# First of 32 steps of a fused attention and MLP kernel: other order, other sharing of ScalarE and VectorE, products of ones at the start

**Profiler page.** The page is one execution under the profiler, slowest core; times in us unless marked ns, Lnnn a source line. Parts: engine busy times, 40 slices in busy tenths (PEclk is TensorE's granted clock), DMA queues, the critical chain, the costliest instruction groups (busy, mean ns, idle before and its releaser), DMA issues.

```text
span 1139.0 us, 31522 instructions
## 1 busy us (share of the span) xinstructions
PE 1125.6 (99%) x12940; PEld 1117.1 (98%) x12940; DVE 916.5 (80%) x1101; ACT 721.9 (63%) x733; POOL 123.4 (11%) x79
## 2 busy tenths in 40 slices
PE   6999999999999999999999999999999999999998
PEld 5999999999999999999999999999999999999998
DVE  8889787778877788877888777888778887778834
ACT  6777665566566666665665666666656666666663
POOL 2100111110111101111001111011110011110111
PEclk9999999999999999999999999999999999999999
DMA  9412324333234243343332442433433334424121
GB/s 254 92 54 64 83 91 118 90 91 105 75 106 117 71 110 80 89 117 87 94 97 77 111 117 67 115 78 91 117 82 99 84 87 115 117 64 116 36 58 29
DMA packets 97416, 106.73 MB, mean 94 GB/s; under 512 B 7186, under 2 KB 77729, under 8 KB 97389
## 3 DMA queue, kind: packets, MB, share of 16 engines
q1 hardware_dynamic: 94437, 103.61, 34.9%
q0 software_dynamic: 2512, 2.26, 1.3%
q10 hardware_dynamic: 440, 0.47, 0.2%
HBM read 70.63 MB, written 35.39 MB: 93 GB/s over the span
## 4 chain that ended last, share of the span: by engine, by line
PE 95%; DVE 0%; issue 0%; DVEq 0%
PE hp L991 45%; PE op L1028 35%; PE op L1035 16%; DVE scratch L774 0%; DVE g_lo L736 0%; DVE scratch L770 0%; DVE attn_b L668 0%; DVE wo L699 0%; PE hp L1001 0%; PE hp L894 0%; PE hp L900 0%; DVE scratch L667 0%; DVEq L767 0%
## 5 line engine op out<-in xcount | busy, mean ns | idle before, releaser
L1028 PE MATMUL op<-wo,g_hi 64*128 64x384 f32 x4096 | 600.9, 356 | 0.4 <-DVE g_lo L736 0.3
L1035 PE MATMUL op<-wo,g_lo 64*128 64x192 f32 x4096 | 585.1, 247 | 0.0
L457 ACT ACTIVATE scratch<-hp 128x1024 f32<-128x1024 f32 x255 | 256.6, 1019 | 375.7 <-PE hp L991 374.3
L1035 PEld LDWEIGHTS op<-wo,g_lo 64*128 64x128 f32 x4096 | 493.9, 188 | 0.3
L1028 PEld LDWEIGHTS op<-wo,g_hi 64*128 64x128 f32 x4096 | 486.7, 184 | 1.4 <-issue 0.4
L736 DVE TENSOR_TENSOR g_lo<-scratch,g_hi 128x1024 fp32r<-128x1024 f32 x255 | 324.3, 1272 | 188.8 <-ACT g_hi L468 182.6
L991 PE MATMUL hp<-xT1s,w_hi 64*128 64x512 f32 x2048 | 345.8, 390 | 0.6 <-ACT xT1s L435 0.4
L461 ACT ACTIVATE scratch<-scratch 128x1024 f32<-128x1024 f32 x255 | 270.1, 1059 | 6.1
L991 PE MATMUL hp<-xT1s,w_lo 64*128 64x512 f32 x1024 | 227.7, 391 | 0.0
L991 PEld LDWEIGHTS hp<-xT1s,w_hi 64*128 64x128 f32 x2048 | 223.7, 184 | 4.0 <-PE hp L991 0.9
L649 DVE TENSOR_TENSOR tap<-x_in,w_soft 128x768 f32<-128x768 f32 x186 | 177.5, 955 | 3.2
(11 more groups left out here) (68 smaller groups left out, 270.7 us busy)
## 6 DMA issues: line engine op xcount, KB each, us to landing
x_in<-in_x SPq DMA_DIRECT2D x30, 960.0 KB, 4.9
x_bounce<-x_parts SPq DMA_DIRECT2D x116, 192.0 KB, 3.6
xT1s<-x_bounce SPq DMA_DIRECT2D x29, 512.0 KB, 3.8
xT2s<-x_bounce SPq DMA_DIRECT2D x58, 256.0 KB, 4.9
out<-scratch SPq DMA_DIRECT2D x124, 96.0 KB, 1.8
w_in<-in_weight_gen SPq DMA_DIRECT2D x32, 112.0 KB, 2.0
wo_raw<-in_moe_w_out SPq DMA_DIRECT2D x4, 384.0 KB, 6.8
wo_sums<-in_moe_w_out POOLq DMA_DIRECT2D x4, 384.0 KB, 7.8
```

What stands on the lines that cost most here:

```text
L457: nc.scalar.activation(r[:, b, :], hp[:, PAIR * b:PAIR * (b + 1), :], ACT.Relu).then_inc(relu_done, 1)
L1028: nc.tensor.matmul(op[:, t, 0:2 * D], g_hi[rows[h], g % 2, j, t * P:(t + 1) * P], wo[rows[h], k, :, :].rearrange("p a d -> p (a d)"), star ...
L1035: mm = nc.tensor.matmul(op[:, t, 0:D], g_lo[rows[h], g % 2, j, t * P:(t + 1) * P], wo[rows[h], k, 0, :], start=False, stop=(k == FT - 1 an ...
```

**Timings so far.**

- time, median of 3: 1141.14 us (1140.88 to 1141.27)
- profiled execution: its time / its span: 1140.76 us / 1139.0 us
- PE busy: 1125.6 us, 99% of the span
- PEld busy: 1117.1 us, 98%
- DVE busy: 916.5 us, 80%
- ACT busy: 721.9 us, 63%
- chain that ended last: PE 95% of the span
- granted TensorE clock: 1.00 in every stretch read
- 119.2 to 154.1 us, a stretch of later steps: PE 34.90 of 34.90 us, DVE 28.59, ACT 21.98
- 15 to 45 us, most of the first step: PE 29.85 of 30.00 us, DVE 27.72, ACT 26.99

**Task.**

```python
def _attn_ref(x, weight_gen):
    w = np.exp(weight_gen - np.max(weight_gen, axis=-1, keepdims=True))
    w = w / (np.sum(w, axis=-1, keepdims=True) + 1e-09)
    x_pad = np.concatenate([np.zeros((B, pad, D)), x], axis=1)
    idx = np.arange(S)[:, None] + np.arange(K)[None, :]
    x_unf = x_pad[:, idx, :].reshape(B, S, K, H, group)
    return np.einsum('bshk,bskhg->bshg', w, x_unf).reshape(B, S, D)

def _moe_ref(x, w_in, w_out, s, b):
    h = x @ w_in
    r = np.maximum(h, 0.0)
    g = s * (r * r) + b
    return g @ w_out

def reference(...):
    x = _attn_ref(x, weight_gen).reshape(B * S, D)
    return _moe_ref(x, w_in, w_out, s, b)
```

**Patch.**

- TensorE starts with 14 pairs of matmuls on a tile of ones, whose result is not used; GpSimd writes the ones first.
- In the opening, VectorE does tokens 1 to 3 of tap 5 before it waits for the halo of `x`, and only two of the four tokens of tap 0; ScalarE does the other two as 16 small activations, one for each token and head, before it rounds the first weights.
- The first product of group 0 takes its passes in another order with waits set per pass, and VectorE applies the relu to the second bank of the first pair, ScalarE to the first bank.
- Pairs 1 and 3 are rounded by VectorE instead of ScalarE; in the second step VectorE rounds pair 0.
- The second product of group 0 is done in two halves: all tokens with the first two tiles, then all with the other two.
- The low part of the last group of `w_out` is no longer a subtraction on VectorE; ScalarE writes the negated high part and GpSimd adds `w_out` to it by an accumulating DMA, placed ahead of the two DMAs that fold the sums of `w_out`.

```diff
...
     EPS = 1e-9
-    DVE_TOK = STEP - 1
+    ACT_TOK = 2
+    WARM_UP = 14
     assert B * S == P * TOK and S % TOK == 0 and TOK % (2 * STEP) == 0 and FT == NG * GROUP
...
 
+            nc.gpsimd.memset(ones[:, :], 1.0).then_inc(ones_ready, 1)
             for q in range(PAIR):
...
                 pool.wait_ge(pool_zeroed, q + 1)
-            nc.gpsimd.memset(ones[:, :], 1.0).then_inc(pool_step, 1)
-            pool.wait_ge(pool_step, 1)
+            pool.wait_ge(ones_ready, 1)
             nc.gpsimd.affine_select(out=ident[:, :], in_=ones[:, :], compare_op=ALU.is_equal, fill=0.0,
...
                 tiles = slice(g * GROUP, (g + 1) * GROUP)
-                pool.wait_ge(wo_neg_ready, 1)
-                pool.dma_start(wo[:, tiles, 1, :], w_out_tiles[:, tiles, :], accum_op=ALU.add).then_inc(wo_lo_added, FETCH)
+                pool.wait_ge(wo_neg_ready, g - 1)
+                pool.dma_start(wo[:, tiles, 1, :], w_out_tiles[:, tiles, :], accum_op=ALU.add).then_inc(wo_lo_added[g - 2], FETCH)
 
...
             sum_wo(3)
+            add_wo_to_lo(3)
             fold_sums(NG, 2)
...
                 exp_weights(1)
-                relu(0, 0, True)
+                act.wait_ge(h_ready, 1)
+                nc.scalar.activation(r[:, 0, 0:N], hp[:, 0, :], ACT.Relu).then_inc(relu_done, 1)
+                relu(0, 1, True)
+                act.wait_ge(second_bank_relu_done, 1)
                 square(0, 0)
-                relu(0, 1, True)
                 square(0, 1)
-                hi_of_odd_g(1)
                 hi_of_w1(2)
...
                 relu(0, 3, True)
+                hi_of_wo(1)
                 hi_of_w1(3)
                 square(0, 3)
-                hi_of_odd_g(3)
                 hi_of_wo(2)
...
                 hi_of_wo(3)
+                neg_of_wo(3)
                 act.wait_ge(sb_loaded, 2 * FETCH)
...
                     exp_weights(2)
+                    relu(i, 0)
+                    square(i, 0)
+                    relu(i, 1)
+                    square(i, 1)
+                    hi_of_odd_g(1, i)
                 else:
                     square(i - 1, PAIRS - 1)
-                for q in range(PAIRS - 2):
+                for q in range(PAIR if second else 0, PAIRS - 2):
                     relu(i, q)
...
 
+            def first_products():
+                act.wait_ge(w_soft_ready, 1)
+                act.wait_ge(x_halo_loaded[0], 2 * B * FETCH)
+                act.wait_ge(pool_zeroed, PAIR)
+                act.wait_ge(dve_zeroed, B - PAIR)
+                for t in range(STEP - ACT_TOK, STEP):
+                    for h in range(H):
+                        last = nc.scalar.activation(first_taps[:, 0, t, h * G:(h + 1) * G], x_in[:, 0, t, h * G:(h + 1) * G], ACT.Copy,
+                                                    scale=w_soft[:, t, h, 0:1])
+                last.then_inc(act_tap_ready, 1)
+
+            first_products()
             hi_of_w1(0)
-            hi_of_wo(0)
-            hi_of_wo(1)
             hi_of_attn_a(0, first=True)
...
             hi_of_w1(1)
+            hi_of_wo(0)
             first_step()
...
                 dve.wait_ge(x_loaded[0], FETCH)
-                for k in reversed(range(K)):
-                    if k == K - 2:
-                        dve.wait_ge(x_halo_loaded[0], 2 * B * FETCH)
-                        dve.wait_ge(pool_zeroed, PAIR)
-                        dve.wait_ge(dve_zeroed, B - PAIR)
-                    nc.vector.tensor_tensor(
-                        first_taps[:, k, :, :].rearrange("p t (h g) -> p t h g", h=H),
-                        x_in[:, 0, k:k + STEP, :].rearrange("p t (h g) -> p t h g", h=H),
-                        w_soft[:, :, :, k].unsqueeze(3).to_broadcast([P, STEP, H, G]),
-                        ALU.mult).then_inc(tap_ready, 1)
+                def products(k, first, n):
+                    return nc.vector.tensor_tensor(
+                        first_taps[:, k, first:first + n, :].rearrange("p t (h g) -> p t h g", h=H),
+                        x_in[:, 0, k + first:k + first + n, :].rearrange("p t (h g) -> p t h g", h=H),
+                        w_soft[:, first:first + n, :, k].unsqueeze(3).to_broadcast([P, n, H, G]),
+                        ALU.mult)
+
+                products(K - 1, 0, STEP).then_inc(tap_ready, 1)
+                products(K - 2, 1, STEP - 1)
+                dve.wait_ge(x_halo_loaded[0], 2 * B * FETCH)
+                dve.wait_ge(pool_zeroed, PAIR)
+                dve.wait_ge(dve_zeroed, B - PAIR)
+                products(K - 2, 0, 1).then_inc(tap_ready, 1)
+                for k in reversed(range(1, K - 2)):
+                    products(k, 0, STEP).then_inc(tap_ready, 1)
+                products(0, 0, STEP - ACT_TOK).then_inc(tap_ready, 1)
 
...
 
+            def relu_of_second_bank():
+                dve.wait_ge(h_ready, 1)
+                nc.vector.tensor_scalar(r[:, 0, N:2 * N], hp[:, 1, :], 0.0, None, ALU.max).then_inc(second_bank_relu_done, 1)
+
+            def round_g(i, q):
+                dve.wait_ge(square_done, i * PAIRS + q + 1)
+                dve.wait_ge(g_used, i * NG + q // 2 - 1)
+                nc.vector.tensor_copy(g_hi[:, q // 2 % 2, 0:PAIR, :], r[:, 0, :].rearrange("p (f n) -> p f n", f=PAIR)
+                                      ).then_inc(g_hi_even_ready, 1)
+
...
                 lo_of_w1(1)
+                relu_of_second_bank()
+                lo_of_wo(0, wo_lo_ready)
                 normalise_weights(1)
-                lo_of_wo(0, wo_lo_ready)
                 split_g(0, 0, True, own_rounding=True)
-                split_g(0, 1, True, rounded=True)
+                split_g(0, 1, True)
                 lo_of_w1(2)
-                lo_of_wo(1, wo_lo_ready)
                 taps(1, 1, range(0, 2), FETCH, halo=True, by_pe=True)
                 split_g(0, 2, True)
+                lo_of_wo(1, wo_lo_ready)
+                split_g(0, 3, True)
                 lo_of_w1(3)
-                split_g(0, 3, True, rounded=True)
                 taps(1, 1, range(2, 5), FETCH, halo=True, by_pe=True)
...
                 taps(1, 1, range(5, K), FETCH, halo=True, by_pe=True)
-                lo_of_wo(3, wo_lo3_ready)
                 split_g(0, 6)
...
                 normalise_weights(2)
-                taps(2, 0, range(0, 1), 2 * FETCH, by_pe=True)
+                round_g(1, 0)
                 first_output()
...
                 split_g(1, 1, rounded=True)
-                taps(2, 0, range(1, 4), 2 * FETCH, by_pe=True)
+                taps(2, 0, range(0, 4), 2 * FETCH, by_pe=True)
                 split_g(1, 2)
...
                 pe.wait_ge(tap_ready, K - k)
+                if k == 0:
+                    pe.wait_ge(act_tap_ready, 1)
                 for t in range(STEP):
...
                 if g == 0 and first:
-                    order = [(A, False, (0, 2)), (B, False, (0, 2)), (A, False, (1,)), (B, False, (1,)), (A, True, (0, 2, 1)),
-                             (A_, False, every), (B, True, (0, 2, 1)), (B_, False, every)]
+                    order = [(A, False, (0, 2)), (B, False, (0, 2)), (A, False, (1,)), (A, True, (0, 2)), (B, False, (1,)),
+                             (A, True, (1,)), (B, True, (0, 2, 1)), (A_, False, every), (B_, False, every)]
                     last_of = [(A_, False, 2), (B_, False, 2)]
-                    turns, a_done = (8, 14), 11
+                    turns, a_done = (8, 11), 14
                 else:
...
                             pe.wait_ge(t_hi_ready, 1)
+                        if n == 1:
                             pe.wait_ge(w1_lo_ready, 1)
...
                             pe.wait_ge(t_lo_ready, 1)
-                        if n == 6:
+                        if n == 5:
                             pe.wait_ge(t_hi_both_ready, 1)
...
                             pe.wait_ge(t_lo_both_ready, 1)
-                        if n == 9:
+                        if n == 12:
                             pe.wait_ge(h_bank_left, 1)
...
                             pe.wait_ge(relu_done, i * PAIRS + 2 * g - 1)
+                            if first and g == 1:
+                                pe.wait_ge(second_bank_relu_done, 1)
                             if g == 0 and not by_pe:
...
                 n_before = i * NG + g
-                bank_left, left = (first_half_bank_left, 0) if half == 0 else (op_bank_left, 2 * n_before)
+                halves_before = 0 if g == 0 else 1
+                bank_left, left = (first_half_bank_left, 2 * halves_before) if half == 0 else (op_bank_left, 2 * n_before)
                 if first and g < 2:
...
                 elif first:
-                    pe.wait_ge(wo_lo_added, FETCH)
-                if half == 0:
-                    pe.wait_ge(wo_lo3_ready, 1)
+                    pe.wait_ge(wo_lo_added[0], FETCH)
+                if half == 0 and g == NG - 1:
+                    pe.wait_ge(wo_lo_added[1], FETCH)
                 if half == 1:
```

(20 more changed lines are left out.)

**Outcome.** Slower: a run takes 3.4% more time than it did.

The changed kernel takes 1180.41 us (median of 6 runs, 1177.36 to 1182.90) where the kernel before took 1141.20 us in the same runs. The ratio is 1.0344, 95% interval 1.0327 to 1.0361: 3.4% or 39 us slower. The profiled execution took 1178.94 us, with a span of 1177.2 us.

A forecast was written before the change was run, and what follows sets the result against it. TensorE was taken to bound the kernel, so only an earlier start or passage of its first step counts; resuming 1.9 us sooner, with what follows unchanged, gave 1139.2 us, range 1138.1 to 1140.7.

The forecast's parts named there:

- which the change leaves alone: TensorE's later steps: it runs there without a wait, so the gain is at most a few us of 1141.
- costed the products of ones by their time: Start of TensorE: the products only raise the clock early, matmuls ran fast before too, so they are given nothing.
- The rival that it gave for a slower time: Column sums: added DMA delays the folds, TensorE waits over 4 us, 1143.5 us; chance of slower 0.04.
- first product at 13.3 instead of 14.51 us: Opening: VectorE's, ScalarE's and the first weights' work ends sooner, so the first product starts 1.2 us earlier.
- ScalarE's 16 pieces: Opening: 16 small activations of some 0.2 us each, from 8.0 to 11.5 us.
- VectorE's last split of the step: End of first step: the split, which ended at 46.82 us, then ends near 44.9.
- TensorE resumes 1.9 us sooner: First step, at 46.96 us: TensorE goes on 1.9 us sooner after VectorE's last split; what follows keeps its length.
- VectorE's sum: First step: VectorE gains 1.2, about 1.8 and 0.95 us, takes on 0.65 for relu and about 1.3 for roundings.

**Why the prediction was wrong.**

**The main cause.** The kernel became 39 us slower, 1180.41 against 1141.20 us, because the change, by its 14 pairs of products of ones, puts 113 instructions more ahead of TensorE's loop (112 of them the products), the part of its program that it repeats from the fourth step on, and from its new place the loop has to be fetched again at every return to its head. The profile shows 137 packets on the instruction queue instead of 20, and 13 waits of about 2.1 us, 27.4 us in all, at the first matmul behind the jump. A pass of two steps took 69.76 us before and 72.7 us in the mean after, and 13 passes times 2.94 us are the 38.2 us by which the span grew. That it is the place and neither the products nor the rest of the change was shown from both sides: the kernel before, with 112 instructions that only pass a semaphore already reached, took 1183.83 us and fetched 137 packets; the whole change with 144 such instructions put in as well took 1145.38 us and fetched 21; the change without the products, or with 5 pairs, took 1140.97 and 1140.78 us and fetched 20.

**The step that failed.** The prediction gave 1139.2 us, within 1138.1 to 1140.7. It said that TensorE runs without a wait in the later steps, "which the change leaves alone", and so bounded the effect by a few us. The change leaves their text alone, not their place in the instruction stream, and there each of 13 passes became 2.94 us longer. The prediction then costed the products of ones by their time and put them at nothing. As work they cost next to nothing: they ended near 6 us, ahead of the first tap at 7.34, and behind them eight matmuls of the first sum took 0.47 us instead of 0.69. Their number of instructions, the term that cost 38.2 us, was not counted. The rival that it gave for a slower time, 1143.5 us, did not have this mechanism either.

**Of the 38.2 us** in the loop, 27.4 are the idle time that the waits show. Counted from the last matmul ahead of the jump to the first behind it, the 13 returns cost 30.2 us more than before (2.26 to 2.75 us each against 0.03), because idle time begins only at the modelled end of a matmul. The granted clock of TensorE, 1.00 all through the loop before, fell to 0.5 of full speed, 1.2 GHz, in four stretches of 3.41 us, each beginning 1.0 to 1.2 us after the first matmul behind a return; at the other nine returns it did not fall. The first of them (windows view after; behind the busy times stand the granted clock, DMA share and GB/s):

```profile
335.40:338.80 3.40, 3.40 (x20) 2.77 (x18) 3.33 (x5) 0.00 (x0) 0.00 (x0) 0.51 0.90 289
```

The passes that hold one last 73.6 to 73.8 us and the others 72.0 to 72.5, in the mean 1.42 us less, so the four stretches cost about 5.7 us by that estimate. The kernel before with the 112 added instructions has four such stretches too, and no profile of a kernel whose loop stayed in the instruction memory has one inside the loop. Why the clock fell behind these returns and not behind the others is open. The remaining 2.3 us, 0.2 a return, were not taken apart.

**The opening.** Forecast: first product at 13.3 instead of 14.51 us. It came at 14.12, because the halo of `x` landed 0.6 us later than in the trace before (work on it started at 8.58 instead of 8.00). Counted from there the product came after 5.54 us instead of 6.51, a gain of 1.0 for the forecast 1.2. ScalarE's 16 pieces took 3.40 us, 0.21 each, as estimated. In the profiled execution with 5 pairs the halo came by 7.93 and the product started at 13.44. The mechanism was right; the arrival of a transfer, taken as fixed, varied by 1 us between executions (7.9 to 9.0 us in the profiles of the changed versions), and most of the gain with it. Without the products of ones the product came 5.84 us behind the halo, the last transposes still at the slower speed, 0.65 us for eight. So in the opening the products were worth some 0.3 us, which the prediction had put at nothing; the end times do not show it (1140.97 us without them, 1140.78 with 5 pairs).

**The rest of the first step.** Forecast: VectorE's last split of the step ends near 44.9 us instead of 46.82, and TensorE resumes 1.9 us sooner behind the transposes. The split ended at 46.04, and TensorE was 0.8 us ahead, at 46.19 instead of 46.96 us. The late opening accounts for at most 0.8 us of the missing 1.1: with 5 pairs, where the first product came at 13.44 us, the split still ended at 45.73, so VectorE's sum was also some 0.3 to 0.7 us too good; which of its terms, no run shows. The prediction also gave no time to the landing of the added DMA, which that matmul of TensorE waits for too. In the profile of the changed kernel this DMA was issued at 39.9 us and landed 6.2 us later, at 46.1, so that even with the split ended at 44.9 TensorE would have resumed less than 0.1 us sooner there. With 5 pairs it landed at 44.5 us, ahead of the split.

**What took back even that.** The prediction named a delay of the folds by the added DMA, as its strongest way to a slower time, with a wait of over 4 us. It happened, at 0.86 us: the second fold was issued at 47.03 instead of 44.99 us, and the column sums started at 49.58 instead of 49.30. At the first return of the loop the two kernels stood at 186.26 and 186.28 us. So with the loop held in the instruction memory the change is worth nothing that can be measured: ratio 0.9998 (0.9989 to 1.0007) with 5 pairs of products of ones, against a forecast gain of 1.9 us. With the low part put back on VectorE, and no products of ones, the kernel took 1140.87 us against 1140.97: the wait for the folds (0.67 us) was gone, and the wait for VectorE grew from 0.24 to 1.13 us. The two ways are of about equal length, so the shift of work between them gained nothing.

**What to carry to other kernels.**

In a kernel with a long hardware loop, count the instructions that a change puts ahead of the loop on that engine, and compare the instruction queue's packets with those of before: more packets in the steady stretch, and a wait for nothing at the first instruction of each pass, mean that the loop is fetched again. Here a loop of 1648 instructions lost 3.4% by 113 instructions ahead of it and won it back, less the price of the padding, by 144 more, whatever these did; to judge a change at the start of such a kernel, time it a second time with the loop's place restored. Where two engines' chains meet at one matmul, price both before moving work from one to the other.

**What the runs showed of the hardware.**

- A loop of 1648 TensorE instructions either stays resident, with no instruction packet in 13 passes, or fetches 9 packets of 16 KB a pass and waits 2.0 to 2.6 us at the jump. With 0, 1, 41 and 257 instructions more ahead of it than in the kernel before it stayed resident (20 or 21 packets in the whole kernel, passes of 69.76 us), and with 112 and 113 it did not (137 packets, passes of 72.8 and 72.7 us in the mean).
- The Trainium skill, Runtime: NRT & Kernel Launch, section Instruction fetch mechanics, states 128 KiB for TensorE, 2048 instructions, refilled in blocks of 16 KiB or 256 instructions. By these figures the loop is 6.4 blocks long and touches 7 or 8 of them, depending on its start, and with 8 touched one more fetched ahead would make the 9 packets; this is an estimate from the page's figures. The runs agree with it in the 9 packets a pass, the packet size of 16 KB and the return to residence after a shift of one block and one instruction. The same section also speaks of only two lines of 16 KiB being held, and of a fetch stall where a taken branch leads outside the current window of two pages. The fetched loop agrees with the stall, at 2.0 to 2.6 us; the resident loop, which jumps back 1648 instructions without a packet, speaks against the two lines for TensorE, and the measurement decides. Which address parts the two cases was not measured: one boundary lies between shifts of 41 and 112, another between 113 and 257.
- Behind 4 of the 13 returns that wait for instructions TensorE's clock was granted at 0.5 for 3.41 us, in both kernels whose loop was fetched again. It began 1.0 to 1.5 us after the engine had gone on, and the engine was busy up to each wait.
- Instructions that only wait for a reached semaphore are not free on a busy engine. Where they stand in a row TensorE takes one such instruction every 0.105 us. Eight lots of 18 delayed the first return by 4.7 us; eight lots of 14 delayed it by 2.0 us, of which 0.45 stood ahead of the first product.
